# A linear-attention and two-layer MLP kernel: the third batch's activations stored after the fourth batch's weights are loaded, and the last head pair finished inside the last output group

## The edit

It has four parts.

1. The ticks end three earlier (`END`). The second half of the last output group of batch 2, the last pair's `num_by_token` and everything of the mixing of batch 2 from `hu(0, 0)` on are written out behind the ticks. `num_by_token` now stands between the two halves of output group 7, and VectorE's normalisation runs beside the second half. `hu` and `x1_by_token` no longer share the `mb` banks: they go to `mb`, `pjb` and `qnb` banks (`XLB`, `HLB[0]`). All three pieces of `x1_by_token(2, 1, i)` come before `hidden(3, 0)`, and `tu(2, 1)`, now in `tpb`, follows `hidden(3, 0)` instead of `hidden(3, 1)`.
2. On SyncE, all weights of `hidden(3, j)` are loaded before the wait for the mixing and the store of `x1`.
3. On SyncE, `us` for the second preparation is loaded before the seventh piece of second-MLP weights, and the later ones are each loaded behind the stores of the tile before (the loop is written out).
4. On VectorE, `split_u(2)` stands behind the second MLP's step j = 13 of the first tile, not behind step 15.

```
-    END = PERIOD * (NP - 1) + T_OUT + 2
+    END = PERIOD * (NP - 1) + CQ0 + 2
...
-        return b != B - 2 or (m, piece) < (17, 2)
+        return b != B - 2 or m < 15
...
+    TPN["o", NP - 1] = len(TPN)
...
-        XLB, TLB, HLB = LASTB[2], LASTB[3], [LASTB[0], LASTB[1], LASTB[2], LASTB[3]]
+        XLB = [LASTB[5], LASTB[4], LASTB[2]]
+        TLB, HLB = LASTB[0], [[LASTB[7], LASTB[4], LASTB[3], LASTB[7]], LASTB[0:4]]
... SyncE
+            for c in range(2):
+                load_wout(B - 1, c)
             for j in range(WR, J1):
                 load_win(B - 1, j)
-                if j == 5:
-                    sp.wait_ge(s_u, 2 * CC * (B - 1))
-                    sp.dma_start(u_dram[:, :, (B - 2) * S:(B - 1) * S], x1[:, :, :]).then_inc(s_ust, 16)
+            sp.wait_ge(s_u, 2 * CC * (B - 1))
+            sp.dma_start(u_dram[:, :, (B - 2) * S:(B - 1) * S], x1[:, :, :]).then_inc(s_ust, 16)
...
             sp.wait_ge(s_ust, 16 * (B + 1))
+            sp.wait_ge(s_uld, 2)
+            sp.wait_ge(s_ulp, 2)
+            load_u(us, s_us, 1)
... VectorE
+            denominator(NP - 1)
+            reciprocal(NP - 1)
+            normalise(NP - 1)
+            for w in range(2):
+                add_hu(b - 1, 0, w, HLB[0][w])
+            transposed_low("o", NP - 1)
+            for i in range(XP):
+                x1_low(b - 1, 1, i, XLB[i])
+                if i < 2:
+                    add_hu(b - 1, 0, 2 + i, HLB[0][2 + i])
...
-            split_u(2)
+                elif j + AHEAD == J2:
+                    split_u(2)
... TensorE
+            e = 2 * CC - 1
+            pe.wait_ge(s_ox, 2 * CC * (b - 1) + e)
+            outputs(b - 1, e, 0, J1 // 2, M[:, out_bank(e), :])
+            num_by_token(NP - 1)
+            outputs(b - 1, e, J1 // 2, J1, M[:, out_bank(e), :])
+            hu(b - 1, 0, 0, HLB[0][0])
+            pe.wait_ge(s_dif, PERIOD * NP)
+            hu(b - 1, 0, 1, HLB[0][1])
+            transposes("o", NP - 1)
+            hu(b - 1, 0, 2, HLB[0][2])
+            x1_by_token(b - 1, 1, 0, XLB[0])
+            pe.wait_ge(s_u, 2 * CC * (b - 1) + 2)
+            hu(b - 1, 0, 3, HLB[0][3])
+            for i in range(1, XP):
+                x1_by_token(b - 1, 1, i, XLB[i])
             for j in range(J1):
                 for half in range(2):
-                    if j == 0 and half == 0:
-                        pe.wait_ge(s_xml, XP * (2 * b - 1) + XP - 1)
-                    elif j == 0:
+                    if j == 0 and half:
                         pe.wait_ge(s_u, 2 * CC * (b - 1) + CC)
-                    elif j == 1:
-                        pe.wait_ge(s_dif, PERIOD * NP)
-                    else:
+                    elif j > 1:
                         pe.wait_ge(s_rel, 2 * (J1 * b + j - 2) + half + 1)
...
                 if j == 0:
-                    pe.wait_ge(s_num, NP)
-                    x1_by_token(b - 1, 1, XP - 1, XLB)
-                if j == 1:
                     tu(b - 1, 1, TLB)
```

More of the change, by code:

```diff
@@ L427, in _ @@
                 weights(tick)
[L428 to L431, removed]
+                if tick in (END - 3, END - 2, END - 1):
+                    load_win(B - 1, tick - END + 3)
                 b = ended_at(tick - 1)
@@ L479, in store_y @@
                              yt[:, t % 2, :]).then_inc(s_out[t % 2], 16)
[L481 to L484, removed]
+            for n in range(1, NT):
                 sp.wait_ge(s_y, (n + 1) * CC)
@@ L488, in _ @@
                     store_y(n, n - 1, t)
+                if n + 1 < NT:
+                    sp.wait_ge(s_uld, n + 2)
+                    sp.wait_ge(s_ulp, n + 2)
+                    load_u(us, s_us, n + 1)
             last = out.rearrange("b s c -> (b s) c")[(NT - 1) * TW:NT * TW, :].rearrange("(t p) c -> p t c", p=P)
@@ L665, in mlp @@
                     x1_high(b, g, i, M[:, mix_bank(g), :])
-                for e, _, last in out_parts(m, piece):
+                for e, _, last in out_parts(m, piece) if beside(b, m, piece) else []:
                     if last == J1:
@@ L715, in _ @@
             b = B - 1
+            out_evac(b - 1, 2 * CC - 1, M[:, out_bank(2 * CC - 1), :])
+            transposed_high("o", NP - 1)
+            for i in range(XP):
+                x1_high(b - 1, 1, i, XLB[i])
             for j in range(J1):
@@ L721, in _ @@
                 if j == 0:
-                    x1_high(b - 1, 1, XP - 1, XLB)
-                if j == 1:
                     mix_high(b - 1, 1, TLB)
@@ L997, in _ @@
                 if j == 0:
-                    x1_low(b - 1, 1, XP - 1, XLB)
-                if j == 1:
                     mix_low(b - 1, 1, TLB)
@@ L1002, in _ @@
                     for w in (2 * j - 6, 2 * j - 5):
-                        add_hu(b - 1, 1, w, HLB[w])
+                        add_hu(b - 1, 1, w, HLB[1][w])
             split_u(1)
@@ L1296, in _ @@
                     for w in (2 * j - 6, 2 * j - 5):
-                        hu(b - 1, 1, w, HLB[w])
+                        hu(b - 1, 1, w, HLB[1][w])
             pe.wait_ge(s_u, 2 * CC * b)
```

## The computation

```
phi(x)  = concat(exp(x@w_phi - max|x@w_phi|), exp(-(x@w_phi - max|x@w_phi|)))
attn    = phi(q) @ (phi(k)^T v) / (phi(q) . sum phi(k) + 1e-6)      # 8 heads of 64
h       = relu(attn @ w_in)                                          # 512 -> 1024
x1      = (h * sigmoid(conv3(h))) @ w_out                            # conv over 3 tokens, per channel; 1024 -> 512
u       = x1 + (x1^T @ U @ V)^T                                      # mixing over tokens, rank 32
out     = u + relu(u @ w_ch1) @ w_ch2                                # 512 -> 2048 -> 512
```

## Baseline

| | us |
|---|---|
| median of 3 runs | 943.77 (943.48 to 948.43) |
| the profiled execution, its own time | 946.34 |
| its span, from first to last instruction | 944.8 |
| TensorE busy in the span | 904.6 (96%) |
| VectorE, ScalarE, GpSimd busy | 375.8, 326.1, 89.2 |

### Its profile

One profiled execution on the slowest core, in us unless ns is written; L12 is line 12 of the kernel. 1 busy time (PEld: TensorE's weight loads), 2 busy tenths in 40 slices (PEclk: granted clock), 3 DMA queues, 4 the chain that ended last, 5 costly groups with the idle time before them and its releaser, 6 DMA issues.

```text
span 944.8 us, 14173 instructions
## 1 busy us (share of the span) xinstructions
PE 904.6 (96%) x5752; PEld 838.2 (89%) x5752; DVE 375.8 (40%) x655; ACT 326.1 (35%) x621; POOL 89.2 (9%) x60
## 2 busy tenths in 40 slices
PE   5899999999999999999859999999999999999997
PEld 4667888988898879888859999999999999999997
DVE  5556467335772367742457443211221221122111
ACT  5665564334653445633423332111111111211211
POOL 2322022000220001200023000110010010010000
PEclk9999999999999999999879999999999999999999
DMA  7995631315712146014265242110110110200100
GB/s 176 254 247 140 219 112 39 116 23 155 228 39 80 48 150 196 24 50 181 83 211 173 95 134 79 45 56 1 56 45 1 56 45 1 73 28 2 67 1 33
DMA packets 106030, 88.90 MB, mean 94 GB/s; under 512 B 61040, under 2 KB 92656, under 8 KB 103920
## 3 DMA queue, kind: packets, MB, share of 16 engines
q1 hardware_dynamic: 105968, 88.02, 31.1%
HBM read 70.18 MB, written 17.83 MB: 93 GB/s over the span
## 4 chain that ended last, share of the span: by engine, by line
PE 86%; DVE 4%; DMA 3%; SPq 3%; issue 2%; ACT 1%; ACTq 0%
PE qnb L1050 7%; PE qnb L1052 7%; PE qnb L1051 7%; PE qnb L1146 6%; PE mb L1050 6%; PE kvb L1107 6%; PE mb L1052 6%; PE mb L1051 6%; PE pjb L1050 5%; PE pjb L1052 5%; PE pjb L1051 5%; PE tpb L1050 2%; PE kvb L1052 2%; PE kvb L1050 2%; PE tpb L1052 2%; PE tpb L1051 2%
## 5 line engine op out<-in xcount | busy, mean ns | idle before, releaser
L977 DVE SCALAR_TENSOR_TENSOR c_lo<-qnb,c_hi 128x384 fp32r<-128x384 f32 x94 | 52.4, 557 | 288.1 <-ACT c_hi L744 288.1
L744 ACT ACTIVATE c_hi<-qnb 128x384 fp32r<-128x384 f32 x94 | 46.3, 492 | 297.8 <-PE qnb L1052 297.8
L1050 PE MATMUL qnb<-u_hi,w_b 128*128 128x384 f32 x384 | 129.9, 338 | 0.6 <-issue 0.6
L1052 PE MATMUL qnb<-u_hi,w_b 128*128 128x384 f32 x384 | 128.4, 334 | 0.0
L1051 PE MATMUL qnb<-u_lo,w_b 128*128 128x384 f32 x384 | 128.4, 334 | 0.0
L1050 PE MATMUL mb<-x_hi,winr 128*128 128x288 f32 x224 | 74.8, 334 | 11.5 <-DMA winr<-wi_dram 9.8
L801 DVE TENSOR_REDUCE nm<-pjb 128x4 f32<-128x512 f32 (+1 forms) x80 | 50.6, 633 | 83.7 <-PE pjb L1052 83.6
L503 POOL TENSOR_TENSOR g_lo<-cv,g_hi 128x576 fp32r<-128x576 f32 x32 | 46.6, 1455 | 379.4 <-DVE g_hi L786 379.4
L1050 PEld LDWEIGHTS qnb<-u_hi,w_b 128*128 128x128 f32 x384 | 72.1, 188 | 1.0 <-issue 0.9
L1051 PEld LDWEIGHTS qnb<-u_lo,w_b 128*128 128x128 f32 x384 | 72.2, 188 | 0.0
L1052 PEld LDWEIGHTS qnb<-u_hi,w_b 128*128 128x128 f32 x384 | 72.1, 188 | 0.0
(11 more groups left out here) (251 smaller groups left out, 1932.7 us busy)
## 6 DMA issues: line engine op xcount, KB each, us to landing
winr<-wi_dram SPq DMA_DIRECT2D x32, 512.0 KB, 4.7
woutr<-wo_dram SPq DMA_DIRECT2D x15, 1024.0 KB, 5.9
stage<-in_moe_w_ch_dram SPq DMA_DIRECT2D x32, 256.0 KB, 3.1
us<-u_dram SPq DMA_DIRECT2D x6, 768.0 KB, 4.8
ua<-u_dram SPq DMA_DIRECT2D x6, 768.0 KB, 4.8
kr<-in_k_dram SPq DMA_DIRECT2D x32, 128.0 KB, 2.9
qr<-in_q_dram SPq DMA_DIRECT2D x32, 128.0 KB, 2.8
vt<-in_v_dram SPq DMA_DIRECT2D x32, 128.0 KB, 2.9
```

The costliest lines, as they stand in the source:

```text
L744: nc.scalar.activation(c_hi[:, j % CR, :], CH[j % 2][:, 0:TW], ACT.Relu).then_inc(s_chh, 1)
L977: nc.vector.scalar_tensor_tensor(out=c_lo[:, j % CR, :], in0=CH[j % 2][:, 0:TW], scalar=0.0, in1=c_hi[:, j % CR, :].bitcast(F32), op0=ALU. ...
L1050: mm(o, a_hi, b_hi, start=start, stop=False)
L1052: return mm(o, a_lo, b_hi, start=False, stop=stop)
```

## On the chip

New time over old: 0.984, so faster.

The changed kernel takes 930.76 us (median of 4 runs, 928.91 to 932.27), the kernel before beside it 945.89 us (4 runs, 943.48 to 948.43). The ratio is 0.984 with a 95% interval of 0.980 to 0.988, so 15 us are gone (11 to 19 by the interval). Forecast were 927.0 us, range 923.5 to 931.5, from a gain of 16.75. Of the 3.8 us by which the time is later than the forecast, 2.1 are the median of the kernel before, which moved from 943.77 to 945.89 with the runs added, and 1.6 are the change itself.

A forecast was written before the change was run, and what follows sets the result against it. TensorE's products were taken to bound the kernel, leaving waits and low clock to gain. Terms 12.3 + 6.2 - 1.7 - 0.8 + 0.75 = 16.75 us off 943.77 gave 927.0 us, range 923.5 to 931.5.

The forecast's parts named there:

- The bound: Whole kernel: TensorE's products set the time; a rearrangement can gain only in waits and one place of low clock.
- The weights ahead of the store, 12.3: At `hidden(3, 6)`: earlier weight loads gain 12.3 us, 9.8 of waiting and 2.5 of low clock.
- The end of batch 2, 6.2: Group 7 to `hidden(3, 2)`: three waits and the low clock go, small waits remain; gain 6.2 us, bounds 3.5 and 6.7.
- VectorE and GpSimd, -1.7: Output groups of batch 3: TensorE waits for `g_lo` of j = 6 and 7; loss 1.7 us, bounds 0 and 4.
- The second rival: VectorE and GpSimd exclude each other fully: rounds of 4.4 instead of 3.7 without `add_hu`; time 928.3 us, chance 0.15.
- Group 4's weights, -0.8: Output group 4 waits for `wlast`, landing at 493.1, held by the queue; loss 0.8 us, bounds 0 and 2.6.
- up to 1 us: Sign to look for in the profile: output group 4 waits for `wlast` up to 1 us.
- The two late terms, -2.5 together: Output groups 0 to 3, to group 4: waits for `g_lo` (1.7) and `wlast` (0.8), added up as losses.
- The first rival: Output groups: VectorE keeps up and `wlast` is in time, so 1.7 and 0.8 aren't lost; time 924.5 us, chance 0.16.
- The second MLP, 0.75: Start of its second tile: `split_u(2)` at j = 13 removes the idle; gain 0.75 us, bounds 0 and 0.8.
- The sum: Whole kernel: 12.3 + 6.2 - 1.7 - 0.8 + 0.75 = 16.75 us gained.
- The third rival, another fall of the clock: End of batch 2 or behind output-group waits: one fall costs 2.5 to 2.7 us; time 929.6, both 932.2; chance 0.14.

The follow-up runs named there:

- Experiment 1: The kernel before with only weight loads 6 and 7 moved ahead of the store of `x1`: 936.07 us, ratio 0.990 to the kernel before.
- Experiment 3: The changed kernel with all four first-half `hu` steps of the mixing in one bank, each waiting for the `add_hu` before it: 935.13 us in one run.
- experiment 5: The changed kernel with GpSimd computing only the first 288 of 576 columns of `g_lo` in batch 3, the rest left out: 931.88 us in one run.
- experiment 6: The changed kernel with `g_lo` of j = 6 and 7 of batch 3 computed by VectorE instead of GpSimd: 931.43 us, ratio 0.985 to the kernel before.
- experiment 8: The changed kernel with `wlast` loaded before `us`, `ua`, `stage`; last two `g_lo` on VectorE; ScalarE's third weights step behind evacuating groups 0 to 3: 926.77 us, ratio 0.980.
- experiment 4: The changed kernel with `split_u(2)` put back behind step 15, its early load kept: 931.11 us in one run.
- experiment 7: The changed kernel with group 4's weights (`wlast`) loaded ahead of `us`, `ua` and the `stage` pieces: 929.22 us, ratio 0.983 to the kernel before.

## Looking back

### Why the prediction was right, and what it mis-sized

**The bound.** Right. TensorE's products set the time, and what moved are waits and low clock at the two places and the 0.75 of the second MLP; the two other stretches of the table agree within 0.11 us.

**The weights ahead of the store, 12.3.** Measured 12.43. Experiment 1 gets 12.3 in the same stretch by this part alone and meets late waits of the same two kinds. That the low clock behind the wait would go too (2.5 of it) held.

**The end of batch 2, 6.2.** Measured 6.45. The view marks no wait there any more, but the small one of 0.2 that was forecast for the second half of `hidden(3, 0)` is in the distances (TensorE's timeline of the changed kernel):

```profile
451.08 0.29 PE L1069 MATMUL mb<-x_hi,winr 128*128 128x288 f32 x1
451.44 0.40 PE L1067 MATMUL mb<-x_hi,winr 128*128 128x288 f32 x1
```

These two starts are 0.36 apart and not 0.13, and the chain has VectorE's `add_hu` in front of the second, as forecast. `hidden(3, 0)` started at 449.55 (forecast near 449.3), `hidden(3, 2)` at 457.89 (near 457.7), at clock 1.00. Experiment 3 says which part of it is the banks' (2.7).

**VectorE and GpSimd, -1.7.** Measured 1.26. The mechanism and the dates held, within 0.3 us. The taps of j = 3 to 7 started at 466.26, 470.91, 474.93, 478.34 and 482.14, where 466.2, 470.8, 474.85, 478.5 and 482.3 were forecast; `g_lo` of 7 was due at 490.55 to 490.7 and ended at 490.44 (GpSimd's timeline of the changed kernel, beside the earlier trace rows):

```profile
482.30 1.94 POOL L508 TENSOR_TENSOR g_lo<-cv,g_hi 128x576 fp32r<-128x576 f32 x1 [1.86 <-DVE g_hi L794]
...
488.38 2.06 POOL L508 TENSOR_TENSOR g_lo<-cv,g_hi 128x576 fp32r<-128x576 f32 x1 [0.40 <-DVE g_hi L794]
```

The step of j = 7 came 1.26 late and not 1.7, since that `g_lo` was ready some 0.2 sooner and TensorE itself came to it 0.2 later. The second rival, with rounds of 4.4 where there is no `add_hu`, did not come: they are 3.4 to 3.8. The exclusion itself is there, as the Trainium skill (SBUF — State Buffer, "Who interferes with whom") has it, and experiment 5 shows it by its size: half the GpSimd step gives back 0.6 of the pair of taps and 0.5 of the round. Which engine waits depends on which starts first, as the second tap of a pair shows, first in the kernel before, then in the changed kernel (VectorE's timelines, asked from 500 and from 480 us on):

```profile
499.79 0.82 DVE L860 SCALAR_TENSOR_TENSOR cv<-hb,cw,cv 128x576 f32<-128x576 f32 x1
```

```profile
479.19 1.87 DVE L868 SCALAR_TENSOR_TENSOR cv<-hb,cw,cv 128x576 f32<-128x576 f32 x1
```

In the kernel before GpSimd's step starts at 497.71, ahead of the pair at 497.98: the first tap takes 1.8 us and the second 0.82. In the changed kernel the pair starts at 478.34 and GpSimd's step at 478.51: the first tap takes 0.85, GpSimd's step 1.94 and not 1.44, and the second tap 1.87. Either way the pair loses about 1.0 and not 1.44. In the second case 0.5 of waiting falls on GpSimd, and in the first its step begins before the tap is due.

**Group 4's weights, -0.8.** This is the mis-sized term: 1.9, of which 1.67 are idle and the rest is the end of the last product, which a following product would have overlapped. The sign "up to 1 us" for this wait was missed. The step that failed is the landing time of 5.0, taken from the row of the kernel before. There `wlast` had been held by the last `hidden`, and only 2.6 us of transfers were left ahead of it at its issue; now it was issued right behind the last piece of `stage`, with 5.2 us left ahead. The forecast added up issue times (7.8 us for `us`, `ua` and `stage`) and put that one landing time behind them, with 0.35 for the data still ahead. The date came out nearly right (493.1 forecast, 493.9 measured) by luck: the issue was 1.6 earlier than I had it (the issues of `us`, `ua` and `stage` took 6.3 and not 7.8) and the landing 2.7 longer. The range of this term, 0 to 2.6, held it.

**The two late terms, -2.5 together.** They were added up, and in this kernel that is right, since the steps of j = 6 and 7 push what comes behind them. As prices of a repair it is wrong, and experiments 5 and 6 show it: whoever takes the 1.3 of `g_lo` away gets nothing, because group 4 then waits longer for a transfer whose end, counted from the start of output groups 0 to 3, comes only 0.2 to 0.6 earlier. The first rival, VectorE keeping up and 2.5 less, needs both at once, and experiment 8 comes nearest to that case.

**The second MLP, 0.75.** Measured 0.75; experiment 4 gives it back.

**The sum.** By the medians the gain is 15.13, 1.6 short of 16.75. In the table 1.15 are short: 1.1 at group 4, 0.86 that no part of the change makes, and some 0.8 the other way.

**The third rival, another fall of the clock.** It did not come in the profiled execution of the changed kernel, but came in three of its near relatives, behind waits of 1.94, 2.41 and 2.83, at 1.5 us each and not 2.5 to 2.7. For these three the price was too high; whether 0.14 was a fair chance so few executions can't tell.

### What to carry to other kernels

Before a long wait is taken out, write down what was due during it on the other engines and in the transfer queue, with dates: these are the next waits, and they may lie side by side, so that mending one of them alone shows nothing. Date a transfer from the landing of the transfers ahead of it, not from its issue and a landing time that was measured with less ahead; a load that something waits for soon goes ahead of a bulk prefetch. Where something changes by less than the runs scatter, compare the stretch between two fixed instructions in two traces, as for the 0.75 of experiment 4.

### What the hardware showed that was not expected

The clock fell or did not fall behind waits that look alike. The granted clock stayed at 1.00 behind 0.24, 0.60 and 1.67 within 6 us (the changed kernel) and behind 0.64 and 1.78 within 4 us (experiment 3, at the end of batch 2). It fell to 0.50 behind 0.26, 0.60 and 1.94 (experiment 3, at group 4), behind 2.41 alone (5) and 2.83 alone (6). In experiments 5 and 6 a repair turned three small waits into one longer, and in their profiled executions the clock fell behind it, at 1.5 us; the profiled execution of experiment 6 is also the slowest of its four, 2.4 above their median, and whether the clock fell in the others is not shown. And the same waits ahead of `hidden(3, 0)`, 0.55, 1.26 and 1.75, cost 2.7 us of low clock in one execution and 1.5 in another (experiment 1). What decides this the runs leave open.

The same 1 MB load landed 5.0 to 5.1 us after its issue where the transfer ahead of it had 2.6 us or less to go (the kernel before, experiment 7), and 7.7 after it where that was 5.2 (the changed kernel), while 341 to 345 GB/s were moved in its windows from 485 to 495. In experiment 5 it took 8.8 with 5.3 us ahead.
